# Attention in front of a mixture of experts: maxima placed by two products, one output moved forward, a narrower stationary tile, another load order

**Profiler page.** One profiled execution on the slowest core, in us unless ns is written; L12 is line 12 of the kernel. 1 busy time (PEld: TensorE's weight loads), 2 busy tenths in 40 slices (PEclk: granted clock), 3 DMA queues, 4 the chain that ended last, 5 costly groups with the idle time before them and its releaser, 6 DMA issues.

```text
span 1138.2 us, 18246 instructions
## 1 busy us (share of the span) xinstructions
PE 1115.3 (98%) x6632; PEld 1025.8 (90%) x6633; DVE 500.1 (44%) x1038; ACT 408.9 (36%) x762; POOL 252.7 (22%) x326
## 2 busy tenths in 40 slices
PE   5999999999999999999999999999999999999998
PEld 5999999999889898989998999899999999999997
DVE  6556565768334343434343433544333333333222
ACT  5555555534223332323332333333223222222222
POOL 8566567721110101010101012510010100100000
PEclk9999999999999999999999999999999999999999
DMA  8888777534534343534343735511101110100000
GB/s 191 208 230 191 186 167 165 125 119 147 175 131 167 113 174 104 174 111 166 120 166 120 164 123 150 204 55 38 48 19 47 38 47 18 37 28 0 28 1 28
DMA packets 88703, 128.62 MB, mean 113 GB/s; under 512 B 33532, under 2 KB 43004, under 8 KB 88640
## 3 DMA queue, kind: packets, MB, share of 16 engines
q1 hardware_dynamic: 76128, 96.06, 29.5%
q0 software_dynamic: 7280, 21.77, 6.5%
q10 hardware_dynamic: 5232, 9.96, 3.0%
HBM read 87.52 MB, written 31.06 MB: 104 GB/s over the span
## 4 chain that ended last, share of the span: by engine, by line
PE 96%; DVE 3%; ACT 1%; issue 1%; DVEq 0%; ACTq 0%
PE bank L1551 25%; PE bank L1553 24%; PE bank L1552 24%; PE bank L1669 9%; PE bank L1585 3%; PE bank L1651 2%; PE bank L1650 2%; PE bank L1715 2%; PE bank L1598 2%; PE bank L1630 1%; PE bank L1847 1%; DVE negmax L1129 1%; PE bank L1618 0%; DVE k_aux L1089 0%; ACT xth L933 0%
## 5 line engine op out<-in xcount | busy, mean ns | idle before, releaser
L1522 DVE SCALAR_TENSOR_TENSOR gg<-tt,bank 128x384 f32<-128x384 f32 x96 | 53.2, 554 | 198.6 <-ACT tt L1059 198.6
L1059 ACT ACTIVATE tt<-bank 128x384 f32<-128x384 f32 x96 | 47.2, 492 | 229.1 <-PE bank L1553 227.5
L1669 PE MATMUL bank<-v_aug,ex 128*128 128x128 f32 x960 | 129.3, 277 | 0.0
L1669 PEld LDWEIGHTS bank<-v_aug,ex 128*128 128x128 f32 x960 | 121.8, 192 | 2.3
L1129 DVE TENSOR_REDUCE negmax<-bank 128x1 fp32r<-128x576 f32 (+4 forms) x160 | 83.5, 540 | 82.3 <-PE bank L1585 79.5
L773 POOL DMA_INDIRECT xg<-x_rows,idx x37 | 35.2, 952 | 321.7 <-DVE xtl L1392 313.1
L892 ACT ACTIVATE ex<-bank 128x448 f32<-128x448 f32 (+2 forms) x128 | 61.0, 502 | 84.9 <-PE bank L1651 84.9
L1398 DVE SCALAR_TENSOR_TENSOR ht1l<-bank,ht1h 128x384 fp32r<-128x384 f32 (+1 forms) x64 | 31.4, 490 | 119.5 <-ACT ht1h L937 119.4
L1398 DVE SCALAR_TENSOR_TENSOR ht0l<-bank,ht0h 128x384 fp32r<-128x384 f32 (+1 forms) x64 | 31.4, 490 | 111.9 <-ACT ht0h L937 109.7
L937 ACT ACTIVATE ht1h<-bank 128x384 fp32r<-128x384 f32 (+1 forms) x64 | 28.0, 438 | 145.5 <-PE bank L1553 145.5
L1551 PE MATMUL bank<-xth,wa 128*128 128x256 f32 (+1 forms) x252 | 78.2, 310 | 1.6 <-issue 1.1
(11 more groups left out here) (234 smaller groups left out, 2918.1 us busy)
## 6 DMA issues: line engine op xcount, KB each, us to landing
stage<-in_moe_w SPq DMA_DIRECT2D x64, 512.0 KB, 3.9
y_slots<-gb SPq DMA_DIRECT2D x42, 256.0 KB, 3.8
k_raw<-in_k_t SPq DMA_DIRECT2D x30, 288.0 KB, 5.2
y_slots<-ybuf ACTq DMA_DIRECT2D x15, 512.0 KB, 3.6
v_tr<-in_v_t SPq DMA_DIRECT2D x16, 288.0 KB, 5.2
q_raw<-in_q_t SPq DMA_DIRECT2D x15, 288.0 KB, 4.1
k_aux<-k_hl SPq DMA_DIRECT2D x30, 144.0 KB, 2.9
q_lh<-q_aux SPq DMA_DIRECT2D x30, 144.0 KB, 3.4
```

Source lines behind the costliest of these rows:

```text
L1059: a.activation(tt[:], bank[:, 3 + f % 4, 0:T2], ACT.Relu, bias=0.5, scale=1.0 / 6.0).then_inc(relu_ready, 1)
L1522: d.scalar_tensor_tensor(out=gg[f % 2][:], in0=tt[:], scalar=1.0, in1=bank[:, 3 + f % 4, 0:T2], op0=ALU.min, op1=ALU.mult).then_inc(g_read ...
L1669: last = t_.matmul(bank[:, O_BANK + i, t * ON:t * ON + WN], ex[h % 2][:, at:at + P], v_all[pair % 2][:, v_at:v_at + WN], start=c == 0, sto ...
```

**Timings so far.**

- time, median of 3 runs: 1139.55 us (1139.35 to 1140.58)
- the profiled execution's own time: 1140.0 us
- its span: 1138.2 us
- TensorE busy: 1115.3 us (98%)
- VectorE, ScalarE, GpSimd busy: 500.1, 408.9, 252.7 us
- share of TensorE in the chain that ended last: 96%
- granted TensorE clock: full speed in every slice

**Computes.**

```python
# q, k, v: 4 batches x 8 heads, 576 positions, 64 wide, f32
scores = scale * np.matmul(q, k.transpose(0, 1, 3, 2))
mask = (pos // 64)[:, None] >= (pos // 64)[None, :]     # causal by blocks of 64
scores = np.where(mask, scores, -1000000000.0)
scores = scores - np.max(scores, axis=-1, keepdims=True)
attn = np.exp(scores)
attn = attn / (np.sum(attn, axis=-1, keepdims=True) + 1e-09)
x = np.matmul(attn, v)                                  # -> (2304, 512)
x = moe(x)      # 8 experts, top 2 by noisy logits, relu, 512 -> 1024 -> 512
return mlp(x)   # 512 -> 2048 -> 512 with h * relu6(h + 3) / 6
```

**Patch.** The maxima of the five query tiles go into two planes of negmax, at rows 96, 64 and 32, where they were in four planes at rows 96 and 64. The product with the identity is made for two planes, and ScalarE fetches the rows with three copies. The first of the three output products of query tile 2 goes in front of the maxima of query tile 3, so that four output products (eight instructions) stand there. The last key tile's transposed scores use 64 stationary columns (from head 3 on), and its outputs use 64 rows. SyncE issues the v load of a pair ahead of the copies and the q and k loads of the same turn.

```diff
-        negmax = [sb(att, f"negmax{i}", [P, FULL, MROW + 2], F32R) for i in range(2)]
+        negmax = [sb(att, f"negmax{i}", [P, 2, MROW + 2], F32R) for i in range(2)]
+        MAX_AT = [(0, MROW), (0, BLK), (1, MROW), (1, BLK), (0, BLK // 2)]
...
             for h in range(2, BH):
+                pair = h // 2
+                if h >= 6 and h % 2 == 0:
+                    load_v(pair - 1)
                 copy_parts(h)
...
-                    if h >= 6:
-                        load_v(pair - 1)
...
-                a.activation(q_aux[MROW:MROW + 1, r, 0:512], bank[MROW:MROW + 1, ROW_BANK, :], ACT.Copy)
-                a.activation(q_aux[MROW:MROW + 1, r, 512:S], bank[BLK:BLK + 1, ROW_BANK, 0:BLK], ACT.Copy
+                row = q_aux[MROW:MROW + 1, r, 0:FULL * P].rearrange("p (n i q) -> p n i q", n=2, i=2)
+                for i, at in enumerate((MROW, BLK)):
+                    a.activation(row[:, :, i, :], bank[at:at + 1, ROW_BANK, 0:2 * P].rearrange("p (n q) -> p n q", n=2),
+                                 ACT.Copy)
+                a.activation(q_aux[MROW:MROW + 1, r, FULL * P:S], bank[BLK // 2:BLK // 2 + 1, ROW_BANK, 0:BLK], ACT.Copy
                              ).then_inc(row_placed, 1)
...
-                at = (t, MROW) if t < FULL else (0, BLK)
-                d.reduce_max(negmax[h % 2][:, at[0], at[1]:at[1] + 1], max_view(t), AX.X, negate=True).then_inc(max_done, 1)
+                n, at = MAX_AT[t]
+                d.reduce_max(negmax[h % 2][:, n, at:at + 1], max_view(t), AX.X, negate=True).then_inc(max_done, 1)
...
-                for t in range(FULL):
-                    last = t_.matmul(bank[0:MROW + 2, ROW_BANK, t * P:(t + 1) * P], negmax[h % 2][:, t, :],
+                for n in range(2):
+                    last = t_.matmul(bank[0:MROW + 2, ROW_BANK, n * P:(n + 1) * P], negmax[h % 2][:, n, :],
                                      ident_r[:], start=True, stop=True)
...
-                        view, keys = st_view(h, n, at, at + q1 - q0), slice(c * P, (c + 1) * P)
+                        m = P if c < FULL or h < 3 else BLK
+                        view, keys = st_view(h, n, at, at + q1 - q0)[0:m], slice(c * P, c * P + m)
...
-            def outputs(h, tiles):
+            def outputs(h, tiles, part=None):
...
-                    for c in range(t + 1):
-                        at, v_at = ex_at(c, t * P), (i * NT + c) * ON
-                        last = t_.matmul(bank[:, O_BANK + i, t * ON:t * ON + WN], ex[h % 2][:, at:at + P],
-                                         v_all[pair % 2][:, v_at:v_at + WN], start=c == 0, stop=c == t)
+                    for c in range(*part or (0, t + 1)):
+                        at, v_at, keys = ex_at(c, t * P), (i * NT + c) * ON, P if c < FULL else BLK
+                        last = t_.matmul(bank[:, O_BANK + i, t * ON:t * ON + WN], ex[h % 2][0:keys, at:at + P],
+                                         v_all[pair % 2][0:keys, v_at:v_at + WN], start=c == 0, stop=c == t)
...
                 if out_:
                     outputs(h, (0, 1))
+                    outputs(h, (2,), (0, 1))
                 if more:
                     maxima(h + 2, (3,))
                 if out_:
-                    outputs(h, (2,))
+                    outputs(h, (2,), (1, 3))
```

More of the change, by code:

```diff
@@ L539, in _ @@
             for h in range(2, BH):
+                pair = h // 2
+                if h >= 6 and h % 2 == 0:
+                    load_v(pair - 1)
                 copy_parts(h)
-                pair = h // 2
                 if h == 3:
```

**Forecast.** TensorE was taken to set the pace in attention. Maxima products and moved output 6.1 us, plus narrower stationary 0.4, minus 1 for waits, gave 5.5 us saved, so 1134.0 us; range 1131.5 to 1137.8 us.

**Effect.** The kernel needs nearly the same time, 0.25% more.

The changed kernel took 1141.94 us (median of 13 runs, 1141.01 to 1142.72) against 1139.0 us for the kernel before (13 runs, 1138.22 to 1140.58): ratio 1.0025, 95% interval 1.0018 to 1.0032. It is 2.9 us slower, where 5.5 us less had been forecast.

A forecast was written before the change was run, and what follows sets the result against it.

The forecast's parts named there:

- the sum: Attention stage savings: 6.1 us plus 0.4 minus 1 gives 5.5 us, so 1134.0 us; chance of faster 0.85.
- strongest way to a slower kernel: TensorE in attention: 64-row or 64-column products between full ones break overlap, 0.25 us a head, 1142 us; slower 0.05.
- the other half of the warning, 64 columns: TensorE in attention: products with 64 columns between full ones also break its overlap, within the same 0.25 us a head.
- Two maxima products fewer: Products laying maxima into a row, two of four removed: 0.165 us a head, 5.3 us over 32 heads.
- The moved output: Before the second maximum: one more output product fills the VectorE wait; 0.19 us a head with the maxima, 6.1 us.
- The narrower stationary: Last key tile's scores: the pair with 128 moving columns takes 0.17 us; saving given as 0.4 us in all.
- ScalarE's copies: Three small copies instead of two cost perhaps 0.15 us a head, but scores start well after they end.
- the v load: Load of v issued earlier: it has two heads of slack and brings nothing.
- late routing work: VectorE's routing work holds TensorE in a few heads, 4.5 us in four waits; about 1 us of saving lost there.

**Why the prediction was wrong.**

**The main cause.** The output product of the last key tile, cut from 128 rows to 64, is the only one of 64 rows; the product in front of it has 128 rows and the one behind it 96. Going over to 64 rows and back costs TensorE about 0.4 us a head. With 128 rows put back into the changed kernel the time fell from 1141.94 to 1132.34 us, and with 64 rows put into the kernel before, and nothing else, it rose from 1138.98 to 1149.67 us. With 96 rows it took 1132.15 us, no longer than with 128. The product is no shorter for having half the rows: in a kernel with three 64-row products in a row, four more instructions of 64 rows took 0.11 us each, as those of 128 rows do.

**The step that failed** is the sum, in which this product stood with nothing. The prediction had named products of 64 rows that break TensorE's overlap as its strongest way to a slower kernel, priced at 0.25 us a head and 1142 us, and had given all slower outcomes a chance of 0.05. The way was the real one; leaving it out of the sum was the error. That its 1142 us is nearly the measured time is partly luck, as both of its sizes were too small: 32 x 0.25 = 8 us against the 9.6 us that came back with 128 rows, and a gain of 5.5 us where all the rest of the change brought 6.6. No row of the kernel before shows the 0.25 us, and the other half of the warning, 64 columns, did not come about. No row of the kernel before showed a 64-row product: those beside it had 96, 97 or 128 rows. A shape that no row shows, on the engine that sets the pace, deserved a good part of the chances.

**Two maxima products fewer.** Forecast: 0.165 us a head. Measured: from 0.32 us (107.37 to 107.69) to 0.15 us (108.66 to 108.81). Right.

**The moved output.** It was said that TensorE's scores for the second maximum already waited for VectorE, about 0.1 us a head, and that, with one more output product in front, the wait would end about level with TensorE's work, for 0.19 us a head in all, the two maxima products included. With 128 rows put back, it is 1.36 us from the first maximum to the second (104.17 to 105.53), as before (107.02 to 108.38): the reduction ends at 105.48 (104.72 + 0.76) and the product starts 0.05 us later, as it did before. The forecast had TensorE through at 1.31 us, with 0.8 us for the eight instructions in front; they took 0.86 (104.67 to 105.53), so TensorE too is through only then. From the first maximum to the next scores the kernel before took 2.28 us (100.58 to 102.86) and this one takes 2.06 (104.17 to 106.23): 0.22 us saved a head. Right in mechanism, slightly low in size. The stall itself was nearer 0.05 us than 0.1: it is what 0.22 leaves beyond the 0.17 of the maxima products. No kernel was run without the moved output, so what it brings by itself is not shown.

**The narrower stationary.** Forecast 0.4 us in all. The pair of 128 moving columns, read as 0.17 us (103.31 to 103.48 in the kernel before), takes 0.13 (106.67 to 106.80 with 128 rows put back). The first scores as a whole take 0.57 us (106.23 to 106.80, 128 rows put back) instead of 0.62 (102.86 to 103.48), 0.05 a head, but the next scores take 0.49 (107.08 to 107.57) instead of 0.46 (103.77 to 104.23); why those grew was not tried. Net 0.02 a head, 0.6 us over 29 heads. Unlike 64 rows, 64 stationary columns brought no gap: on the timeline of the changed kernel the two products stand 0.06 us apart.

```profile
104.05 0.34 PE L1659 MATMUL bank<-q_aux,k_aux 97*128 97x384 f32 x1
104.23 0.23 PE L1658 MATMUL bank<-q_lh,k_hl 128*64 128x128 f32 x1
104.29 0.23 PE L1659 MATMUL bank<-q_aux,k_aux 97*64 97x128 f32 x1
104.36 0.45 PE L1591 MATMUL bank<-k_aux,q_aux 96*128 96x384 f32 x2
```

**ScalarE's copies and the v load.** Three copies instead of two take 0.97 us (0.76 + 0.21) instead of 0.80 (0.59 + 0.21), the 0.15 us more of the forecast. They were said to end well before the scores start. That holds but for one early head: in the kernel with 128 rows put back TensorE stands still for 1.03 us until 25.28 us, and the third copy ends just before, at 25.18 (24.97 + 0.21). The changed kernel has the same wait, 0.82 us until 24.68, and the kernel before has none there. ScalarE had begun its work for that head late (at 23.48, after 1.68 us of waiting for a load of k), so whether the longer copies or the loads are to blame is open. The list of TensorE's waits names no v load before or after. The load order was not run by itself; what it does is inside the 6.6 us of the next paragraph.

**The sum without the 64 rows.** With 128 rows put back, all the rest of the change brought 6.6 us (1138.98 to 1132.34), where 5.5 was forecast. Two heads fell from 13.99 to 13.47 us, 0.26 us a head, or 8.3 us over 32. That kernel reaches the experts at 239.6 us, 7.3 us earlier than the kernel before (246.9), and then waits 0.81 us for its tokens, which leaves about the measured 6.6. The forecast did take off 1 us for waits, but for another reason: it had read 4.5 us in four waits for VectorE's maxima as late routing work. Three of the four end between 10 and 16 us (the longest, 1.85 us, at 10.09), before the first output product; only this one of 0.91 us is late:

```profile
207.41 0.50 PE L1585 MATMUL bank<-k_aux,q_aux 96*128 96x288 f32 x2 [0.91 <-DVE negmax L1129]
```

With 128 rows put back those waits come to 4.4 us, no more than before. What that kernel has and the kernel before has not is the 1.03 us at the early head and the 0.81 us for the tokens:

```profile
241.03 1.29 PE L1724 MATMUL bank<-ident,xg 128*128 128x128 f32 x8 [0.81 <-DMA xg<-x_rows,idx_all]
```

**What to carry to other kernels.**

Cutting an operand to fewer rows brought nothing by itself here: instructions of 64, 96 and 128 rows all ran at 0.11 us each. One product of 64 rows a head, in a stream of fuller ones, cost 10 us of 1139. Where zeros already fill the rest of the tile, keep 128 rows, or at least the 96 that ran free here; where 64 rows are needed, put such products side by side. And when a trace has no row for a shape that a change puts on the engine that sets the pace, give that a chance that matches your ignorance, or split the change so that the part whose price is known comes alone.

**What the runs showed of the hardware.**

Going from 128-row f32 products to 64-row ones and back to 96-row ones cost 0.37 us within the outputs (1.42 against 1.05 us) and 0.395 us over the whole head, once for a stretch, whether it held two 64-row instructions or six. 96 rows cost nothing (1132.15 us against 1132.34 with 128), and 64 stationary columns brought no gap between two such products (they start 0.06 us apart, as two of 128 columns do). Other row counts were not run, so where between 64 and 96 the border lies is open.

The Trainium skill, page "TensorEngine Tiling (Array Packing)", section "Key Properties", says that "Changing tiling mode (not just tile) drains the TensorE", and the same page lists, under "Available Configurations", 64 rows by 128 columns apart from 128 by 128. The 0.37 us a head, paid once for a stretch, agrees with such a rule, though this kernel asks for no tiling and only has an operand of 64 rows. The same list has 128 by 64 as a mode of its own, and there the products of 64 stationary columns show no gap; for that case the measurement decides. Whether the 0.37 us is a drain, or only weight loads that can't run ahead of their product, no run here separates: the first load of the 64-row stretch and the first one behind it both start with their products (107.87 us, and 108.28 against 108.29).
